# Tile 0 of a fused convolution and rational FFN kernel, taken in two halves of two tokens

### Which function is being tuned?

```python
def _attn_ref(x, weight_gen):                  # x (4, 4096, 192), weight_gen (4, 4096, 8, 7)
    w = softmax(weight_gen, axis=-1)           # 7 taps for each token and head
    x_pad = zeros of 6 tokens, then x
    ...
    out = np.einsum('bshk,bskhg->bshg', w, x_unf)

def _moe_ref(x, w_in, w_out, a, b):            # 16384 tokens, 192 -> 2048 -> 192, all fp32
    h = x @ w_in
    h2 = h * h
    h3 = h2 * h
    P = a[0] + a[1] * h + a[2] * h2 + a[3] * h3
    Q = 1.0 + np.abs(b[0]) * np.abs(h) + np.abs(b[1]) * h2
    g = P / (Q + 1e-06)
    return (g @ w_out).astype(np.float32)
```

### Which lines change?

In tile 0 the convolution is made for tokens 0 and 1 of each partition over all seven taps, then for tokens 2 and 3. Each half is transposed into a PSUM bank of its own (both parts of the 192 channels in the one bank), copied out, multiplied as fp32 products of 256 columns in place of 512, and split. TensorE's order is: transposes of half 0, products of half 0, transposes of half 1, products of half 1. ScalarE's conversion of the first piece of `w_in` moves from ahead of the copies to behind those of half 0, and its three small operations for the root move to the front. VectorE ends the softmax of tile 0 before it starts that of tile 1. The first window of x comes in two transfers on two queues.

```diff
@@ -66,6 +66,8 @@
     SLOTS = TAPS + 1
     GW = max(GROUP_CHUNKS) * COLS
     PIECES = 4
+    HALF = COLS // 2
+    FIRST_X = (TOK + 1) * D
     PIECE_GROUPS = ((0, 1), (2,), (3,), (4, 5))
     PIECE_UNITS = [slice(GROUP_START[n[0]] * P, (GROUP_START[n[-1]] + GROUP_CHUNKS[n[-1]]) * P) for n in PIECE_GROUPS]
     assert sum(GROUP_CHUNKS) == CHUNKS and D1 == 64 and COLS == 512
@@ -126,6 +128,14 @@
         hps = ctx.enter_context(nc.psum_tensor("hps", [P, 6, COLS], F32))
         ops = ctx.enter_context(nc.psum_tensor("ops", [P, 2, COLS], F32))
 
+        def half_bank(half):
+
+            return ops[:, 0, :] if half == 0 else hps[:, 5, :]
+
+        def of_half(half):
+
+            return slice(half * HALF, (half + 1) * HALF)
+
         def h_of(q):
             first = 3 * (q % 2)
             return hps[:, first:first + GROUP_CHUNKS[q], :].rearrange("p c w -> p (c w)")
...
@@ -289,7 +302,7 @@
                 sp.dma_start(taps_raw[parity][:, :], taps_part[:, bass.ds(s * TAPW, TAPW)]).then_inc(taps_loaded[parity], 16)
 
             load_taps(0, 0)
-            load_x(0, 0)
+            sp.dma_start(xwin[0][:, FIRST_X:], x_windows[:, FIRST_X:(TOK + HALO) * D]).then_inc(x_loaded[0], 16)
             sp.wait_ge(pre_sub, 1)
             load_wi(0)
             load_x(1, 1)
...
@@ -523,6 +536,7 @@
         @block.scalar
         def _(act):
             act.preload_act_table_set("natural_log_exp_and_others")
+            act.dma_start(xwin[0][:, 0:FIRST_X], x_windows[:, 0:FIRST_X]).then_inc(first_x_loaded, 16)
             act.dma_start(taps_raw[1][:, :], taps_part[:, TAPW:2 * TAPW]).then_inc(taps_loaded[1], 16)
             act.dma_start(coef[:, 0:4], a.partition_broadcast(P)).then_inc(small_loaded, 16)
             act.dma_start(coef[:, 4:6], b.partition_broadcast(P)).then_inc(small_loaded, 16)
...
@@ -558,19 +572,31 @@
                 act.wait_ge(wi_loaded[piece], 16)
                 act.activation(wi_hi[:, :, units], wi_raw(piece), ACT.Copy).then_inc(wi_hi_ready, 1)
 
-            wi_hi_piece(0)
-            act.wait_ge(xt_ps0, 1)
-            act.activation(xt_raw[0], ops[:, 0, :], ACT.Copy).then_inc(xt_raw_ready, 1)
-            act.wait_ge(xt_ps1, 1)
-            act.activation(xt_raw[1], ops[0:D1, 1, :], ACT.Copy).then_inc(xt_raw_ready, 1)
-            hi_part0(0, 0, ops[:, 0, :])
-            first_hi_part1(0, 0, ops[:, 1, :])
+            def first_raw(half):
+
+                act.wait_ge(first_ps, half + 1)
+                bank, to = half_bank(half), of_half(half)
+                act.activation(xt_raw[0][:, to], bank[:, 0:HALF], ACT.Copy)
+                act.activation(xt_raw[1][:, to], bank[0:D1, HALF:COLS], ACT.Copy).then_inc(xt_raw_ready, 1)
+
+            def first_hi(half):
+
+                bank, to = half_bank(half), of_half(half)
+                act.activation(xt_hi[0][:, to], bank[:, 0:HALF], ACT.Copy)
+                act.activation(xt_hl[0][0:D1, to], bank[0:D1, HALF:COLS], ACT.Copy).then_inc(first_hi_ready, 1)
+
             act.wait_ge(small_loaded, 2 * 16)
             act.activation(absb[:, :], coef[:, 4:6], ACT.Abs).then_inc(coef_ready, 1)
             act.wait_ge(coef_ready, 1)
             act.activation(root[:, 0:1], absb[:, 1:2], ACT.Ln, bias=1e-30).then_inc(root_log, 1)
             act.wait_ge(root_log, 1)
             act.activation(root[:, 0:1], root[:, 0:1], ACT.Exp, scale=0.5).then_inc(root_guess, 1)
+
+            first_raw(0)
+            first_hi(0)
+            wi_hi_piece(0)
+            first_raw(1)
+            first_hi(1)
 
             def first_chunks():
 
@@ -707,13 +733,24 @@
                 dve.tensor_tensor(per_head(taps[parity]), per_head(taps[parity]), over_taps(tap_inv[parity]),
                                   ALU.mult).then_inc(pre_taps, 1)
 
+            def first_product_of(k, half):
+
+                cols = slice(half * ROW // 2, (half + 1) * ROW // 2)
+                of_heads = slice(half * NH // 2, (half + 1) * NH // 2)
+                dve.tensor_tensor(first_prod[k][:, cols].rearrange("p (n g) -> p n g", g=HEAD_DIM),
+                                  shifted(xwin[0], k)[:, of_heads, :], tap(taps[0], k)[:, of_heads, :],
+                                  ALU.mult).then_inc(first_conv, 1)
+
             def pre_conv():
 
                 dve.wait_ge(pre_taps, 1)
-                dve.wait_ge(x_loaded[0], after_dmas(0, 0))
+                dve.wait_ge(first_x_loaded, 16)
                 for k in range(TAPS):
-                    dve.tensor_tensor(first_prod[k].rearrange("p (n g) -> p n g", g=HEAD_DIM), shifted(xwin[0], k),
-                                      tap(taps[0], k), ALU.mult).then_inc(first_conv, 1)
+                    if k == 2:
+                        dve.wait_ge(x_loaded[0], after_dmas(0, 0))
+                    first_product_of(k, 0)
+                for k in range(TAPS):
+                    first_product_of(k, 1)
 
             def wi_lo_piece(piece):
 
@@ -746,12 +783,17 @@
                     last.then_inc(xt_lo_half_ready, 1)
 
             pre_softmax_start(0, 0)
+            pre_softmax_end(0, 0)
             pre_softmax_start(1, 1)
-            pre_softmax_end(0, 0)
             pre_conv()
             pre_softmax_end(1, 1)
-            lo_part0(0, ops[:, 0, :], 1)
-            first_lo_part1(0, ops[:, 1, :], 2)
+            for half in range(2):
+                bank, to = half_bank(half), of_half(half)
+                dve.wait_ge(first_hi_ready, half + 1)
+                dve.tensor_tensor(xt_lo[0][:, to], bank[:, 0:HALF], xt_hi[0][:, to].bitcast(F32),
+                                  ALU.subtract).then_inc(xt_lo_ready, 1)
+                dve.tensor_tensor(xt_hl[0][D1:P, to], bank[0:D1, HALF:COLS], xt_hl[0][0:D1, to].bitcast(F32),
+                                  ALU.subtract).then_inc(xt_lo_ready, 1)
             dve.wait_ge(root_guess, 1)
             dve.reciprocal(root[:, 1:2], root[:, 0:1]).then_inc(root_inverse, 1)
             dve.wait_ge(root_inverse, 1)
...
@@ -848,6 +890,22 @@
                                         row[:, TOK * P + n * P:TOK * P + (n + 1) * P], ident[:, :])
                 last.then_inc(xt_ps1, 1)
 
+            def first_transposes(half):
+
+                bank = half_bank(half)
+                for k in range(TAPS):
+                    pe.wait_ge(first_conv, half * TAPS + k + 1)
+                    flags = dict(stop=k == TAPS - 1, is_transpose=True, skip_group_check=True)
+                    for j in range(2):
+                        token = 2 * half + j
+                        pe.matmul(bank[:, j * P:(j + 1) * P], first_prod[k][:, token * D:token * D + P], ident[:, :],
+                                  start=(k == 0 and j == 0), **flags)
+                    for j in range(2):
+                        token = 2 * half + j
+                        last = pe.matmul(bank[0:D1, HALF + j * P:HALF + (j + 1) * P],
+                                         first_prod[k][:, token * D + P:(token + 1) * D], ident[:, :], start=False, **flags)
+                last.then_inc(first_ps, 1)
+
             def adding_transposes(products, made, steps=range(TAPS)):
 
                 for k in steps:
@@ -864,21 +922,21 @@
                 if k == TAPS - 1:
                     last.then_inc(xt_ps1, 1)
 
-            def raw_product(q):
-
-                for n in range(GROUP_CHUNKS[q]):
-                    units = slice((GROUP_START[q] + n) * P, (GROUP_START[q] + n + 1) * P)
-                    to = hps[:, 3 * q + n, :]
-                    if q == 0 and n == 0:
-                        pe.wait_ge(wi_loaded[0], 16)
-                        pe.wait_ge(xt_raw_ready, 1)
-                    pe.matmul(to, wi_raw(0)[:, 0, units], xt_raw[0], start=True, stop=False)
-                    if q == 0 and n == 0:
-                        pe.wait_ge(xt_raw_ready, 2)
-                    last = pe.matmul(to, wi_raw(0)[0:D1, 1, units], xt_raw[1], start=False, stop=True)
-                    if q == 0 and n < GROUP_CHUNKS[0] - 1:
+            def raw_product(half):
+
+                to = of_half(half)
+                pe.wait_ge(wi_loaded[0], 16)
+                pe.wait_ge(xt_raw_ready, half + 1)
+                for n in range(GROUP_CHUNKS[0]):
+                    units = slice(n * P, (n + 1) * P)
+                    pe.matmul(hps[:, n, to], wi_raw(0)[:, 0, units], xt_raw[0][:, to], start=half == 0, stop=False,
+                              skip_group_check=True)
+                    last = pe.matmul(hps[:, n, to], wi_raw(0)[0:D1, 1, units], xt_raw[1][:, to], start=False,
+                                     stop=half == 1, skip_group_check=True)
+                    if half == 1 and n < GROUP_CHUNKS[0] - 1:
                         last.then_inc(first_chunk_ready, 1)
-                last.then_inc(h_ready, 1)
+                if half == 1:
+                    last.then_inc(h_ready, 1)
 
             def first_product(q, parity, first=False):
 
@@ -909,8 +967,10 @@
 
             def first_tile():
 
```

(32 more changed lines are left out.)

### Where does the old version spend its time?

The page is one execution under the profiler, slowest core; times in us unless marked ns, Lnnn a source line. Parts: engine busy times, 40 slices in busy tenths (PEclk is TensorE's granted clock), DMA queues, the critical chain, the costliest instruction groups (busy, mean ns, idle before and its releaser), DMA issues.

```text
span 1313.0 us, 19353 instructions
## 1 busy us (share of the span) xinstructions
PE 1305.6 (99%) x6975; PEld 1182.1 (90%) x6975; DVE 1185.7 (90%) x851; ACT 1251.0 (95%) x1075; POOL 1060.2 (81%) x691
## 2 busy tenths in 40 slices
PE   9999999999999999999999999999999999999999
PEld 7889999999999999999999999999999999998998
DVE  8899898988989989989899899899898898899887
ACT  6999999999999999999999999999999999999997
POOL 5788888888888888888888888888888888888423
PEclk9999999999999999999999999999999999999999
DMA  8755445446454555455554545544545545444333
GB/s 270 162 118 136 117 102 111 117 117 137 97 125 96 118 132 117 102 111 117 117 136 98 124 96 119 133 117 102 111 117 117 135 98 126 91 114 102 84 73 73
DMA packets 36575, 153.95 MB, mean 117 GB/s; under 512 B 4048, under 2 KB 10960, under 8 KB 36560
## 3 DMA queue, kind: packets, MB, share of 16 engines
q0 software_dynamic: 19152, 102.38, 39.7%
q1 hardware_dynamic: 16976, 51.27, 11.5%
q10 hardware_dynamic: 432, 0.12, 0.0%
HBM read 38.80 MB, written 12.58 MB: 39 GB/s over the span
## 4 chain that ended last, share of the span: by engine, by line
PE 95%; POOL 2%; ACT 1%; DVE 1%; DMA 1%; issue 1%; POOLq 0%; ACTq 0%
PE ops L904 49%; PE hps L894 43%; PE hps L841 1%; POOL second_row L381 1%; POOL second_row L435 1%; DMA den<-beta 1%; PE hps L953 0%; PE hps L847 0%; ACT den L639 0%; ACT num L649 0%; ACT beta L642 0%; PE ops L967 0%; DVE num L792 0%; DVE num L798 0%; DVE gate L774 0%
## 5 line engine op out<-in xcount | busy, mean ns | idle before, releaser
L904 PE MATMUL ops<-wo,gate 128*128 128x192 f32 x4072 | 692.6, 326 | 1.2 <-DVE gate L774 1.1
L904 PEld LDWEIGHTS ops<-wo,gate 128*128 128x128 f32 x4072 | 671.3, 190 | 18.4 <-issue 1.5
L792 DVE SCALAR_TENSOR_TENSOR num<-num,coef,hps 128x1536 f32<-128x1536 f32 (+1 forms) x192 | 313.1, 1631 | 105.2 <-ACT num L649 104.2
L774 DVE SCALAR_TENSOR_TENSOR gate<-num,coef,den 128x1536 f32<-128x1536 f32 x191 | 396.3, 2075 | 1.6 <-ACT den L612 0.7
L365 POOL TENSOR_TENSOR conv_row<-conv_row,prod 128x768 f32<-128x768 f32 x145 | 315.1, 2173 | 11.4
L798 DVE SCALAR_TENSOR_TENSOR num<-num,coef,hps 128x1536 f32<-128x1536 f32 (+1 forms) x192 | 314.2, 1637 | 6.8
L362 POOL TENSOR_TENSOR prod<-xwin,taps 128x768 f32<-128x768 f32 x174 | 312.5, 1796 | 2.3
L649 ACT ACTIVATE num<-hps,coef 128x1536 f32<-128x1536 f32 (+1 forms) x192 | 269.3, 1402 | 0.0
L609 ACT ACTIVATE den<-den 128x1536 f32<-128x1536 f32 x191 | 259.0, 1356 | 3.5 <-DMA den<-beta 3.3
L612 ACT ACTIVATE den<-den 128x1536 f32<-128x1536 f32 x191 | 257.3, 1347 | 5.1
L405 POOL DMA_DIRECT2D den<-beta x127 | 112.0, 882 | 166.9 <-ACT beta L642 158.0
(11 more groups left out here) (81 smaller groups left out, 855.0 us busy)
## 6 DMA issues: line engine op xcount, KB each, us to landing
den<-beta POOLq DMA_DIRECT2D x127, 768.0 KB, 5.8
xwin<-in_x_windows SPq DMA_DIRECT2D x32, 960.0 KB, 4.7
out<-out_sb SPq DMA_DIRECT2D x31, 384.0 KB, 5.9
taps_raw<-in_weight_gen SPq DMA_DIRECT2D x31, 112.0 KB, 5.5
second_row<-second_row POOLq DMA_DIRECT2D x5, 384.0 KB, 5.2
wo<-in_w_out SPq DMA_DIRECT2D x1, 1536.0 KB, 12.7
gate<-in_w_in SPq DMA_DIRECT2D x2, 640.0 KB, 8.3
gate<-in_w_in SPq DMA_DIRECT2D x2, 384.0 KB, 9.6
```

Of the source, the lines that this page charges most:

```text
L774: dve.scalar_tensor_tensor(slot(gate, g), slot(num, g), coef[:, 0:1], slot(den, g), ALU.add, ALU.mult).then_inc(gate_ready, 1)
L792: dve.scalar_tensor_tensor(slot(num, g), slot(num, g), coef[:, 2:3], h_of(q), ALU.add, ALU.mult).then_inc(num2_ready, 1)
L904: last = pe.matmul(ops[:, j // 2, (j % 2) * D:(j % 2 + 1) * D], gate[:, g % GATE_RING, n * COLS + j * P:n * COLS + (j + 1) * P], wo[:, c, ...
```

### How fast was the old version?

| | |
|---|---|
| median of 3 runs | 1315.69 us (1314.82 to 1316.06) |
| the profiled execution, its own time | 1314.83 us |
| its span | 1313.0 us |
| busy: PE, PEld, DVE, ACT, POOL | 99%, 90%, 90%, 95%, 81% |
| chain that ended last, by engine | PE 95%; POOL 2%; ACT 1%; DVE 1%; DMA 1%; issue 1% |
| granted TensorE clock | full speed |

### Did it help?

Change in run time: +0.38%.

The changed kernel takes 1320.33 us (median of 7 runs, 1320.22 to 1321.26) against 1315.69 before: the ratio is 1.0038, 95% interval 1.0028 to 1.0047. It is slower by 4.6 us, where 3.1 were forecast. The profiled execution took 1320.57 us, its span is 1318.7; that is 5.7 above the profiled one of before (1314.83), which lies 0.9 under its kernel's median, while 1320.57 lies 0.2 over the median of its own. Why the kernel before ends now at 1314.7 and now at 1316.1 is not shown: there is a trace of one execution only.

A forecast was written before the change was run, and what follows sets the result against it. Bound by TensorE's chain back through ScalarE and GpSimd to group 0: Square 3.8 us later, GpSimd's accumulate 3.1 later, nearly all carried to the end; 1315.7 + 3.1 = 1318.8 us, range 1317.0 to 1320.4.

The forecast's parts named there:

- the path up to the Square: Start of group 0: second transposes done 18.35, copies 19.05, second hi copies 19.65, subtractions 0.9, root operations 0.9, about 21.4.
- The Square was put 3.8 us later: ScalarE's first Square of group 0 waits for VectorE's root and comes at about 21.4, 3.8 us later than before.
- GpSimd was given 0.7 us of slack: GpSimd's group 0 accumulate, before at 22.99 right after its products, would wait for the last Square until about 26.1, 3.1 later.
- the change acts only at the start: Whole kernel: the change acts only in the first 23 us.
- its delay passes through: From 68 us TensorE runs back to back; a delay of group 0 passes through unless idle time on ScalarE and GpSimd absorbs it.
- halving frees nothing on TensorE: Tile 0 convolution: halving frees little, TensorE's unchanged work stays in series behind the warm-up; products end about 22.5 against 20.70.
- The 4.6 us of ScalarE's work: ScalarE, group 0: 4.6 us of solid work up to the num pass, moving it from 22.23 to about 26.0.
- ScalarE gives back about 1.0: ScalarE's wait for the second tile's transposes: about 1.0 us of the delay is given back there.

### Why was the prediction right on the direction and too small in the size?

Forecast were 1318.8 us, 3.1 above before; measured were 1320.33, 4.6 above.

The main cause of the slowdown is that group 0's rational function starts later and the whole kernel hangs on it: the changed kernel starts ScalarE's num pass of group 0 (its pass over the numerator, at once for all chunks) at 28.02 us in place of 22.23, and GpSimd's first accumulating DMA, the first accumulate below, at 28.78 in place of 22.99, 5.79 us later both; 5.7 to 5.9 us are what every batch of TensorE from 72 us on is late, to the last. The largest part is the order on TensorE. The products of the first half, 12.40 to 16.13, stand ahead of the second half's transposes. With only the order turned, both transposes and then both products, the second half's copies start at 14.67 in place of 19.45 and the num pass at 24.67 in place of 28.02, and the kernel took 1317.35 us in place of 1320.33. The next part is the doubled number of fp32 products: with the order turned, the root early and x in one transfer the num pass starts at 24.01, and at 22.37 with six products at full width in place of the twelve.

The forecast had the direction, and the path up to the Square; two of its steps failed. The Square was put 3.8 us later and came 5.79 later, 2.0 too few. And GpSimd was given 0.7 us of slack, so that 3.8 became 3.1; it had none. With both put right the sum is 3.1 + 2.0 + 0.7 = 5.8. The traced executions do lie 5.74 us apart. That 1320.33 still lies inside the stated range of 1317.0 to 1320.4 is luck: the rows came from an execution of 1314.83 us while the shift was added to the median of 1315.7, and with the right shift of 5.8 the same sum gives 1321.5, outside that range.

Point by point:

- That the change acts only at the start, and that its delay passes through: right. In the changed trace the delay of TensorE's batches is 5.88 us at 72 us and 5.72 at the end.
- That halving frees nothing on TensorE, because VectorE's products and TensorE's transposes go at one pace and TensorE's work remains in series: right. Six half-width fp32 products took 3.73 us, within the forecast 3.2 to 3.8; both halves 7.5, where six at full width took 6.3.
- That VectorE's three small operations for the root of |b1| stand behind the second half's subtractions and hold up the first Square, ScalarE's pass that needs the root: right in mechanism, forecast at 21.4, measured at 23.41. The 4.6 us of ScalarE's work from there to the num pass were right too (23.41 to 28.02). This is the term that failed first, by 2.0 us, in three pieces. The first half was transposed at 11.57, not 11.0: the split transfer of x made the first taps land 1.0 us later, and VectorE's first product started at 7.50 in place of 6.51, behind TensorE's warm-up. The copies and the second transposes took about 0.4 more than summed, so that the second hi copies ended at 20.64, not 19.65. And the root operations took 1.80 us in place of the 0.9 read from the trace before: one pass over a single column took 1.41 us in place of 0.51. GpSimd was working both times; the pass ended 0.02 us after one of GpSimd's passes did before (17.40 against 17.38), and 0.01 us after in the changed kernel (23.18 against 23.17). What was read as a duration was mostly a wait, and its length is how far GpSimd's pass still had to go. The row of before:

```profile
16.89 0.51 DVE L758 SCALAR_TENSOR_TENSOR root<-root,absb 128x1 f32<-128x1 f32 x1
```

- That GpSimd had slack, so that its accumulate would come only 3.1 later for a Square 3.8 later: wrong, and the reading was at fault. In the trace before, the accumulate follows the end of the last Square (22.36) by 0.63 us, and in the changed one too (28.15 to 28.78). The chain named GpSimd's own products, which ended at 22.75, but the Square was a second wait that bound it. The two came within 0.4 us of each other, so the accumulate moves by all of the Square's delay. The same 0.63 to 0.64 us stand in five more traces, wherever the Square ended last. The last Square of before:

```profile
21.66 0.70 ACT L589 ACTIVATE beta<-hps,root 128x512 f32<-128x512 f32 x1
```

- That ScalarE gives back about 1.0 at the wait for the second tile's transposes: it did (its copy starts at 33.64 against 29.02, 4.6 later in place of 5.8), but VectorE did not: its first gate pass (numerator times reciprocal, which frees TensorE's second product) starts at 40.09 against 34.25, 5.8 later, behind splits and num passes without a pause. Slack on one engine is worth nothing where another carries the same delay.

What the experiments make of the parts: with the root operations put ahead of the subtractions alone the kernel took 1319.32 us, 1.0 less; with the order alone 3.0 less; with x in one transfer and the softmaxes in the old order 0.25 less in the medians, which is within noise, and 0.8 us less in the position of the num pass; with all three 1316.56, 3.8 less than the change and 0.9 above before, where 1.1 was expected. The three are not additive, since the root no longer binds once the order is turned.

The other explanation was TensorE's clock. In the changed kernel TensorE sits idle for 2.28 us before group 0's second product, the granted clock falls to 0.72 on average, and that batch takes 5.82 us in place of 4.14. The chain that ended last runs through that batch, and TensorE never waits again behind it. But the end of the kernel follows the position of GpSimd's first accumulate, with and without a slow batch. The time of the traced execution less that position is 1291.8 us before the change and 1291.7 with only the order turned, both without a slow batch; it is 1291.8 in the changed kernel, 1291.9 with x in one transfer and 1291.8 with all three edits, all with a slow batch of 5.82 us (with the root early, also with the slow batch, 1292.5, in an execution 0.7 above its kernel's median). The loss of the slow batch is taken up by waits that TensorE has anyway (1.4 us before the change, after 44 us): its next batch of second products is 7.5 us late (51.31 against 43.80), the one behind it 6.2 (57.43 against 51.22), and by 72 us it is 5.88 late, just what ScalarE is (65.92 against 60.05 for the same pass). So this is not what made the change slow. With the gap filled by ten idle products the first batch took 4.17 us, but another batch, at 58.58 us, became slow, and the kernel took 1323.07 us.

That a slow batch can cost shows there and with full-width products, where one stands at 55.77 us and 1320.15 us were measured, although group 0 started almost as early as before the change; two of its ten executions took 1316.1. In both traces a gate pass of 4.7 us stands ahead of the slow batch, held up by two passes of GpSimd one after the other. Not settled: why these executions fall into that pattern, and what the doubled number of products costs in time, where 1.64 us is its price in position.

### What carries over to other kernels?

Splitting a prologue in halves overlaps only engines that are free: write down the serial order of the busiest one, and see what the second half has in front of it. Where a consumer needs the whole (here all of group 0, and a scalar that is computed behind the last split), work on the first half that is put ahead of the second half's only delays the end. When an engine was released by the last of two waits that ended close together, take the slack from the second one, not from the instruction before it. Positions read from one traced execution belong to the time of that execution: a shift found in them is to be added to that time, or the distance to the median has to be carried along.

### What did the runs show of the hardware?

VectorE's passes with two SBUF inputs wait for the GpSimd pass that is running. The scalar_tensor_tensor on one column of `root` took 0.51 us before and 1.41 after (1.06 to 1.42 in the six experiments); in all eight traces it ended 0.01 to 0.03 us after a GpSimd pass ended. The gate pass of 1536 columns takes 1.72 us where GpSimd leaves it alone. In the changed kernel it took 2.00 at 54.53 and ended at 56.53, 1.63 after a GpSimd pass (54.90); with full-width products it took 4.71 and ended at 55.71, 1.60 after the second of two GpSimd passes, 50.18 to 52.03 and 52.30 to 54.11; with the gap filled it took 4.75 and ended at 58.52, 1.62 after the second of two (56.90). So it is a wait for the other engine's whole pass and not a shared rate, and a waiting VectorE pass can lose to the next GpSimd pass too, 0.27 us later. The Trainium skill says so in kind ("GPSIMD Engine Reference", 1. Specifications: the SBUF interfaces are shared with VectorE, with contention for its instructions that have two SBUF inputs); these traces agree, and give the size. VectorE's passes of 1536 columns over `num`, which read one operand from PSUM, took 1.72 to 1.82 us in the first 75 us of every trace.

The fp32 products of 256 columns took 0.63 us each and those of 512 columns 1.05: half the columns cost 0.6 of the time. TensorE's granted clock fell after idle stretches of 2.28 us (changed kernel), 2.67 and 3.18 us, but not after 2.30 us in the kernel with the order turned, whose next batch took 4.14 us, while 2.30 us in the one with x in one transfer brought 5.82: the length of the gap alone does not tell whether the next batch is slow.
